# Layer 2's fifth product ahead of the second, and the pooled maximum scaled by ScalarE

## The diff under test

Two things are changed in attention and one in layer 2. From the fourth pair on (the last one alone and all mixed ones) the product of the three pooled maxima with the scale is a ScalarE activation ahead of the exponentials, where it was a VectorE operation; ScalarE then waits for its own write. In the mixed blocks the pooled reciprocals move from behind the third tile's maximum to behind the second's. In layer 2's steps TensorE runs p5 before p2, and VectorE makes w_sum before the first h_lo. For p5 the wait is now for four of the seven pieces of y_lo, and for p2 still for six.

```diff
--- before.py
+++ after.py
@@ -275,7 +275,7 @@
         xt_raw_ready, xt_hi_ready, xt_lo_ready = sem("xt_raw_ready"), sem("xt_hi_ready"), sem("xt_lo_ready")
         qT_copied, kT_copied = sem("qT_copied"), sem("kT_copied")
         qTs_ready, kTs_ready = sem("qTs_ready"), sem("kTs_ready")
-        max_p_ready, max_ready = sem("max_p_ready"), sem("max_ready")
+        max_p_ready, max_ready, max_scaled = sem("max_p_ready"), sem("max_ready"), sem("max_scaled")
         exp_done = sem("exp_done")
         eps_added, recip_ready = sem("eps_added"), sem("recip_ready")
         attn_ready = sem("attn_ready")
@@ -310,6 +310,18 @@
         def pooled_scale(u):
 
             return (HD ** -0.5 if isinstance(u, int) and u == 0 else 1.0) / FACTOR ** 2
+
+        def scaled_by_act(u):
+
+            return not isinstance(u, int) or u >= HALF_PAIRS - 1
+
+        def pooled_maxima(u, mode):
+
+            return u + 1 if mode == ALONE else 2 * u + 2 - HALF_PAIRS
+
+        def maxima(u, j):
+
+            return 2 * u + HALF_PAIRS - 1 + j if scaled_by_act(u) else 3 * u + j + 1
 
         def attnT_p_copies(u, mode):
 
@@ -779,16 +791,17 @@
                     pe.wait_ge(y_added, YS_LAYER1 - 3 + p)
                     bank_free(3, p)
                     product2(bank(BANK_B, p), weight_sum(S2, p), token_sum(T2_), True, False, p6_done)
-                pe.wait_ge(y_lo_ready, Y_PARTS * b + 6)
-                pe.wait_ge(wa_lo_ready, KC * (w + 1))
-                for p in range(PAIRS2):
-                    pe.wait_ge(p1_copied, PAIRS2 * (v + BLOCKS7) + p + 1)
-                    product2(bank(BANK_A, p), weights(0, 1, p), tokens(1, 0), False, True, p2_done)
+                pe.wait_ge(y_lo_ready, Y_PARTS * b + 4)
                 pe.wait_ge(s_lo_ready, 3 * (j + BLOCKS7) + 2)
                 for p in range(PAIRS2):
                     pe.wait_ge(y_added, YS_LAYER1 - 1 + p)
                     bank_free(2, p)
                     product2(bank(BANK_C, p), weight_sum(S1, p), token_sum(T1_), True, False, p5_done)
+                pe.wait_ge(y_lo_ready, Y_PARTS * b + 6)
+                pe.wait_ge(wa_lo_ready, KC * (w + 1))
+                for p in range(PAIRS2):
+                    pe.wait_ge(p1_copied, PAIRS2 * (v + BLOCKS7) + p + 1)
+                    product2(bank(BANK_A, p), weights(0, 1, p), tokens(1, 0), False, True, p2_done)
                 for p in range(PAIRS2):
                     pe.wait_ge(u2_ready, PAIRS2 * (v + BLOCKS7) + p + 1)
                     product2(bank(BANK_B, p), weights(1, 0, p), tokens(0, 1), False, False, p7_done)
@@ -916,7 +929,13 @@
 
             def exponentiate(u, j, mode):
 
-                act.wait_ge(max_ready, 3 * u + j + 1)
+                if j == 0 and scaled_by_act(u):
+                    act.wait_ge(max_p_ready, pooled_maxima(u, mode))
+                    nc.scalar.activation(neg_max[:, STATS[0]], neg_max[:, STATS[0]], ACT.Copy, scale=pooled_scale(u)
+                                         ).then_inc(max_scaled, 1)
+                    act.wait_ge(max_scaled, u + 2 - HALF_PAIRS)
+                else:
+                    act.wait_ge(max_ready, maxima(u, j))
                 if mode == ALONE and u > 0:
                     act.wait_ge(attn_turned, 3 * (u - 1) + j + 1)
                 out, width, scale = (attn_p, POOLED, pooled_scale(u)) if j == 0 else (attn, WIN, 1.0)
@@ -1268,8 +1287,8 @@
                 for at, bank, n in runs:
                     nc.vector.tensor_reduce(neg_max[:, at:at + n], psum[:, bank, 0:n * width].rearrange("p (t k) -> p t k", t=n),
                                             X, ALU.max, negate=True).then_inc(max_ready if j else max_p_ready, 1)
-                if j == 0:
-                    dve.wait_ge(max_p_ready, u + 1 if mode == ALONE else 2 * u + 2 - HALF_PAIRS)
+                if j == 0 and not scaled_by_act(u):
+                    dve.wait_ge(max_p_ready, pooled_maxima(u, mode))
                     nc.vector.tensor_scalar(neg_max[:, STATS[0]], neg_max[:, STATS[0]], pooled_scale(u), None,
                                             ALU.mult).then_inc(max_ready, 1)
 
@@ -1459,11 +1478,11 @@
                     nc.vector.tensor_tensor(u2_sum[:, p, 0:width], bank(BANK_B, p), p1_sum[:, p, 0:width], ALU.add
                                             ).then_inc(u2_ready, 1)
                 for p in range(PAIRS2):
-                    hidden_lo(0, 0, 0, p, BANK_A)
-                for p in range(PAIRS2):
                     dve.wait_ge(p5_done, PAIRS2 * (v + BLOCKS7) + p + 1)
                     nc.vector.tensor_tensor(w_sum[:, p, 0:width], bank(BANK_C, p), p1_sum[:, p, 0:width], ALU.add
                                             ).then_inc(w_ready, 1)
+                for p in range(PAIRS2):
+                    hidden_lo(0, 0, 0, p, BANK_A)
                 for p in range(PAIRS2):
                     dve.wait_ge(p7_done, PAIRS2 * (v + BLOCKS7) + p + 1)
                     dve.wait_ge(w_ready, PAIRS2 * (v + BLOCKS7) + p + 1)
@@ -1598,8 +1617,8 @@
                 between = {
                     0: [] if isinstance(i, int) else [(take_in, u)],
                     3: [(row_max, u, 0, MIXED)],
-                    4: [(row_max, u, 1, MIXED)],
-                    5: [(row_max, u, 2, MIXED), (reciprocals, u, 0)],
+                    4: [(row_max, u, 1, MIXED), (reciprocals, u, 0)],
+                    5: [(row_max, u, 2, MIXED)],
                     7: [(reciprocals, u, 1)],
                     9: [(reciprocals, u, 2), (copy_attnT_p, u, MIXED)],
                     14: [(add_outputs, u, MIXED, i)],
```

More of the change, by code:

```diff
@@ L781, in step2 @@
                     product2(bank(BANK_B, p), weight_sum(S2, p), token_sum(T2_), True, False, p6_done)
+                pe.wait_ge(y_lo_ready, Y_PARTS * b + 4)
+                pe.wait_ge(s_lo_ready, 3 * (j + BLOCKS7) + 2)
+                for p in range(PAIRS2):
+                    pe.wait_ge(y_added, YS_LAYER1 - 1 + p)
+                    bank_free(2, p)
+                    product2(bank(BANK_C, p), weight_sum(S1, p), token_sum(T1_), True, False, p5_done)
                 pe.wait_ge(y_lo_ready, Y_PARTS * b + 6)
@@ L786, in step2 @@
                     product2(bank(BANK_A, p), weights(0, 1, p), tokens(1, 0), False, True, p2_done)
-                pe.wait_ge(s_lo_ready, 3 * (j + BLOCKS7) + 2)
-                for p in range(PAIRS2):
-                    pe.wait_ge(y_added, YS_LAYER1 - 1 + p)
-                    bank_free(2, p)
-                    product2(bank(BANK_C, p), weight_sum(S1, p), token_sum(T1_), True, False, p5_done)
                 for p in range(PAIRS2):
```

## The program it belongs to

```python
def attn(q, k, v):                     # 2 x 8 heads, 576 tokens, 64 wide
    out_d = sm_attn(q_d, k_d, v_d)     # q, k, v averaged over 4 tokens
    out_up = np.repeat(out_d, 4, axis=2)
    scores = np.where(np.abs(pos[:, None] - pos[None, :]) < 4, scale * q @ k.T, -1e9)
    ...
    return out_up + out_local

def moe(x, w_in, w_out):               # layer 1: 1152 x 512, d_ff 2048
    h = x @ w_in
    return np.where(h > 0, h, np.exp(np.minimum(h, 0)) - 1) @ w_out

def moe2(x, domain_probs, w1, w2):     # layer 2: 4 experts, 1024 wide
    p = domain_probs / (domain_probs.sum(-1, keepdims=True) + 1e-09)
    for e in range(4):
        out += p[:, e:e + 1] * (np.maximum(x @ w1[e], 0.0) @ w2[e])
    return out
```

## Baseline

| | |
|---|---|
| time, median of 3 | 637.81 us |
| the profiled execution's own time | 637.67 us |
| its span in the profile | 635.9 us |
| TensorE matmuls busy | 627.0 us (99%) |
| VectorE / ScalarE / GpSimd busy | 350.3 / 284.2 / 323.1 us |
| chain that ended last | PE 94%, DVE 2%, POOL 2%, ACT 1% |
| granted TensorE clock | full (2.4 GHz) in all 40 slices |

### Profiler output for the unedited kernel

The page is one execution under the profiler, slowest core; times in us unless marked ns, Lnnn a source line. Parts: engine busy times, 40 slices in busy tenths (PEclk is TensorE's granted clock), DMA queues, the critical chain, the costliest instruction groups (busy, mean ns, idle before and its releaser), DMA issues.

```text
span 635.9 us, 13151 instructions
## 1 busy us (share of the span) xinstructions
PE 627.0 (99%) x4788; PEld 582.6 (92%) x4788; DVE 350.3 (55%) x787; ACT 284.2 (45%) x787; POOL 323.1 (51%) x278
## 2 busy tenths in 40 slices
PE   8999999999999999999999999999999999999998
PEld 5789999999999999989899899899899889989987
DVE  5966556464669767854365265255365355355352
ACT  5887565665768677543152152152142142242210
POOL 3785544444587999988065065064164163160200
PEclk9999999999999999999999999999999999999999
DMA  9873515151221322211011011022011021010012
GB/s 187 190 225 89 145 68 148 60 130 64 96 83 67 132 66 66 67 68 67 1 66 67 2 66 66 0 66 66 0 66 66 0 69 63 0 67 2 0 51 100
DMA packets 51636, 46.11 MB, mean 73 GB/s; under 512 B 31632, under 2 KB 34192, under 8 KB 51600
## 3 DMA queue, kind: packets, MB, share of 16 engines
q1 hardware_dynamic: 50416, 45.34, 24.2%
q10 hardware_dynamic: 1184, 0.30, 0.2%
HBM read 43.27 MB, written 2.36 MB: 72 GB/s over the span
## 4 chain that ended last, share of the span: by engine, by line
PE 94%; DVE 2%; POOL 2%; ACT 1%; issue 0%; DVEq 0%
PE psum L574 17%; PE psum L576 16%; PE psum L575 16%; PE psum L644 10%; PE psum L648 10%; PE psum L646 10%; PE psum L717 2%; PE psum L715 2%; PE psum L716 2%; POOL x_lo L1708 1%; PE psum L566 1%; PE psum L559 1%; PE psum L423 1%; PE psum L430 1%; PE psum L463 1%; PE psum L532 1%
## 5 line engine op out<-in xcount | busy, mean ns | idle before, releaser
L1692 POOL TENSOR_TENSOR wb_lo<-wb_raw,wb_hi 128x512 fp32r<-128x512 f32 x64 | 82.0, 1295 | 183.4 <-ACT wb_hi L959 183.4
L1500 DVE SCALAR_TENSOR_TENSOR o_acc<-psum,gate_now,o_acc 128x512 f32<-128x512 f32 (+1 forms) x73 | 54.2, 743 | 125.7 <-PE psum L576 125.4
L576 PE MATMUL psum<-wb_hi,h_lo 128*128 128x512 f32 (+1 forms) x292 | 113.0, 387 | 0.0
L575 PE MATMUL psum<-wb_lo,h_hi 128*128 128x512 f32 (+1 forms) x292 | 113.0, 387 | 0.0
L574 PE MATMUL psum<-wb_hi,h_hi 128*128 128x512 f32 (+1 forms) x292 | 112.7, 386 | 0.0
L1069 ACT ACTIVATE h_hi<-psum 128x320 fp32r<-128x320 f32 (+1 forms) x128 | 52.4, 412 | 87.5 <-DVE psum L1471 39.5
L1692 POOL TENSOR_TENSOR wa_lo<-wa_raw,wa_hi 128x512 fp32r<-128x512 f32 x60 | 77.5, 1315 | 16.5 <-ACT wa_hi L1000 16.5
L1075 ACT COPY sums<-psum 128x256 f32<-128x256 f32 (+1 forms) x32 | 12.8, 400 | 153.7 <-PE psum L648 153.7
L644 PE MATMUL psum<-x_hi,wa_hi 128*128 128x256 f32 (+2 forms) x228 | 67.3, 295 | 0.8 <-POOL x_lo L1708 0.8
L648 PE MATMUL psum<-x_hi,wa_lo 128*128 128x256 f32 (+2 forms) x228 | 67.4, 296 | 0.0
L646 PE MATMUL psum<-x_lo,wa_hi 128*128 128x256 f32 (+2 forms) x228 | 67.3, 295 | 0.0
(11 more groups left out here) (201 smaller groups left out, 1664.9 us busy)
## 6 DMA issues: line engine op xcount, KB each, us to landing
wa_raw<-in_moe_w_in SPq DMA_DIRECT2D x8, 1024.0 KB, 5.2
wb_raw<-in_moe_w_out SPq DMA_DIRECT2D x8, 1024.0 KB, 5.1
wa_raw<-in_moe_w SPq DMA_DIRECT2D x8, 1024.0 KB, 4.9
wb_raw<-in_moe_w SPq DMA_DIRECT2D x8, 1024.0 KB, 5.1
out<-o_acc SPq DMA_DIRECT2D x8, 256.0 KB, 2.0
v_win<-in_v SPq DMA_DIRECT2D x20, 80.0 KB, 3.6
q_in<-in_q SPq DMA_DIRECT2D x10, 144.0 KB, 4.3
v_in<-in_v SPq DMA_DIRECT2D x5, 288.0 KB
```

The source lines that it names most:

```text
L575: nc.tensor.matmul(bank_cols, w_hi(n), x_lo_(n), start=False, stop=False)
L576: last = nc.tensor.matmul(bank_cols, w_lo(n), x_hi_(n), start=False, stop=(n == chunks - 1))
L1500: nc.vector.scalar_tensor_tensor(o_acc[:, m, cols], psum[:, DOWN2_BANKS[(MT * half + m + n) % 2], cols], gate_now[:, m:m + 1], o_acc[:, m, ...
L1692: nc.gpsimd.tensor_tensor(lo[:, c, :], raw[:, c, :], hi[:, c, :].bitcast(F32), ALU.subtract).then_inc(lo_ready, 1)
```

## On the chip

Change in run time: -0.17%.

The changed kernel took 637.16 us (median of 21 runs; 636.72 to 639.3), the kernel before 638.34 us beside it (637.73 to 642.02, 21 runs): ratio 0.9983 with a 95% interval of 0.9977 to 0.9989, so 1.1 us less, within 0.7 to 1.5. The 637.81 us ahead of the prediction are the median of the first three of these 21, two of which are the lowest of all. Both profiled executions are single draws, 637.67 us before and 637.44 us after, and their difference of 0.2 us is not the effect of the change.

What follows compares the result with a forecast made beforehand. The prediction took TensorE to bound the kernel, with gains only where it stands still: 0.35 us in attention plus 1.04 us at layer 2's border, 1.4 us in sum, 637.81 to 636.4 us; range 635.8 to 637.1 us.

Steps and rivals of the forecast that it cites:

- the border in layer 2: Between layer 2's two token parts, TensorE's second product waits for GpSimd's x_lo; running the fifth first removes all 1.04 us.
- 0.35 us in the fourth pair: Attention alone: scaling on ScalarE starts the exponentials 0.3 to 0.5 us sooner; 0.35 us passes on to the last mix.
- No new wait: Layer 2 with p5 first: third and fourth products keep two products of cover, so no new TensorE wait was expected.
- the rest of layer 2, put at nothing: Layer 2 beyond the border: fifth product's weight sums ready over a us early next step, elsewhere assumed; no term in the sum.
- GpSimd's normalisations: End of attention alone: they might hold the last mix where it was, so only the border counts, 636.8 us; no separate chance.
- the starting level: Whole kernel: the time before the change, taken as 637.81 us, from which the forecast 1.4 us was subtracted.
- the mixed blocks cost nothing: Mixed blocks: 0.2 to 0.3 us more on ScalarE and reciprocals one step sooner should cost and give nothing.

## Looking back

### Why the prediction was right in its direction and wrong in its range

The prediction was 636.4 us, 635.8 to 637.1, from 1.04 us at the border in layer 2 and 0.35 us in the fourth pair, taken off 637.81 us. Measured were 637.16 us, and 1.1 us (0.7 to 1.5) less than the kernel before in runs beside it. The forecast difference of 1.4 us lies in that interval. By the measured ratio it is 0.17% less; more than 0.2% less had been given 0.55, within 0.2% 0.41.

**The main cause is the border in layer 2, as forecast.** TensorE used to stop at the second product there, whose x_lo (the lo part of the tokens) GpSimd was still making; now it runs the fifth product first, whose operands are ready. From GpSimd's first x_lo operation to the next down product (the one with the experts' output weights) it took 18.98 to 19.00 us in all six traces with the old order, and 17.95 and 17.93 us in the two with the new one. That is 1.04 to 1.06 us, which the gap in the trace before had shown: 0.94 us from when the next matmul was due to when it started, and 0.1 us for its slow successor. The new order alone, with attention untouched, made the kernel 0.9 us faster (ratio 0.9986, 0.9977 to 0.9994).

**"No new wait" held, but the rest of layer 2, put at nothing, cost 0.2 us.** In the rest of layer 2 TensorE waits for nothing in the trace, but each of the seven remaining steps on 256 columns (the smaller token part) takes TensorE 0.03 us longer from its first matmul to the down product: 9.99 us, in the traces with the old order 9.96. The steps of 320 columns are the same to 0.01 us. Seven times 0.03 are 0.21 us, and from the down product to the end of the span the two traces with the new order take 355.43 and 355.51 us, the six with the old one 355.18 to 355.25. The starts of the matmuls show it as a slightly wider spacing, not as a gap, and which operand or engine makes it is not known; it was not tried.

**The 0.35 us of the fourth pair were read from one trace, and are not shown in the time.** They rest on two steps. The first is that VectorE's scaling costs 0.74 us. In the five traces where VectorE scales the fourth pair it took 0.74, 0.69, 0.72, 0.45 and 0.17 us, as it fell against GpSimd's adds, and ScalarE got from the end of the pooled maximum to its copy of qT in 6.99, 6.94, 6.96, 6.71 and 6.47 us. In the three where ScalarE scales it was 6.61 to 6.63 us. So the change gives 0.3 to 0.4 us in three of the five cases, 0.1 us in one, and would cost about 0.15 us in the last (an estimate from these stretches).

The second is that the gain passes on to the last mix. The prediction feared that GpSimd's normalisations would hold it there; where it was held in a trace, it was by a load. ScalarE's first copy that rounds layer 1's weights stands ahead of the last copy of attention, and ScalarE waited for these weights 1.05 us in the unchanged kernel's second trace, 1.07 us with attention's part alone, and 0.96 us with the mixed blocks' part alone. In the other three traces with this load in its old place it didn't wait, among them the one the prediction was read from and that of the changed kernel, where the gain reached the last mix: 8.40 us from maximum to mix, before 8.79. The three that waited are executions of 640.99, 640.42 and 638.87 us, above the medians of their kernels (638.44, 638.19 and 638.39 us), so how often the load is a gate near the median is not shown. With the weights' load moved ahead of the fifth pair's, ScalarE no longer waited for weights, but TensorE waited 0.66 us for k_in, that pair's k, in one trace, and the time did not fall (ratios 1.0024 and 1.0017). With attention's part alone the kernel took 638.19 us against 638.21 (ratio 1.0002, 0.9991 to 1.0012); that excludes neither nothing nor the 0.35 us, and what this part is worth on average stays open.

**The step that failed is the starting level, which was taken from too few runs.** It is the largest error of the prediction, and without it the result is inside the range. The three times before the prediction had a median of 637.81 us; with 18 more beside the changed kernel the same kernel had 638.34 us, 0.53 more, and 638.21 and 638.18 us in sets of 35 and 23 runs. Taken off 638.34 us, the forecast 1.4 us gives 636.9 us, 0.2 us from the measured 637.16 us. The terms as measured are 1.04 us at the border, less 0.2 behind it, and 0 to 0.35 in attention. Taken off 638.34 us they give 637.15 to 637.5 us; taken off 637.81 us, 636.6 to 637.0 us, which is inside the range. As the result lies only 0.06 us above the range, the 0.2 us behind the border would have made the difference as well. The range of 635.8 to 637.1 us had no room for half a us of level, though its three runs alone spread over 0.7 us.

**That the mixed blocks cost nothing was right, as far as the runs can tell.** With the scaling moved only there the ratio was 1.0007 (0.9994 to 1.002), and TensorE took 224.85 us from the last mix to the border, before 224.97.

### What to carry to other kernels

When one engine waits for a tile that another is still making, look for work further down its own queue whose operands are ready. Here that work lasted 1.76 us, longer than the wait, and the wait's full 1.04 us, seen as late matmul starts, came back there, though 0.2 us were lost behind it. An operation that lasts far longer than its size suggests may owe that to where it falls against another engine, and this differs from execution to execution. Before passing a gain on down a chain, ask at each join what else arrives there and by how little it is early: a load that was in time by less than the spread of its landings is a gate in other executions, and one trace doesn't show it. Ask also for the level: with an effect of 0.2%, three runs of the kernel before are not a reference, and the ratio of runs taken side by side is.

### What the runs showed of the hardware

A VectorE operation on three numbers per partition took 0.17 us for the third pair, where GpSimd was idle. Where it began beside a GpSimd add in the fourth pair and took longer, it took 0.45 to 0.74 us, with its end within 0.03 us of that add's end. Trace of the kernel before, third pair:

```profile
22.28 0.17 DVE L1273 TENSOR_SCALAR neg_max<-neg_max 128x3 f32<-128x3 f32 x1
```

The Trainium skill, SBUF — State Buffer, section Who interferes with whom, has tensor_scalar among the VectorE operations that can take the port pair shared with GpSimd, and says that the one that comes second blocks until the first has finished. The traces agree: 0.74, 0.69, 0.72 and 0.45 us in the four traces where it began beside GpSimd's add, and 0.17 us in the one where it began 0.08 us ahead of the add, in the last 0.12 us that the profile gives to the add before. ScalarE's 0.21 us for the same work was the same beside GpSimd's add in all three traces that had it there.

After a wait for a late load TensorE's clock can fall for some microseconds, which here cost 1.4 to 2.9 us beside the wait. In the unchanged kernel's second trace TensorE had waited 1.71 us for the last mix; from within the slice of 39 to 40 us its granted clock was 0.50, which is 1.2 GHz, for 3 us, and the stretch from the last mix to the border took 226.4 us, against 224.85 to 225.04 in the five traces that kept the full clock. The kernel with attention's part alone did the same after a wait of 1.74 us (226.4 us). With the weights' load moved as well there were two waits of 0.66 us, the clock was low from 38 to 44 us, and the stretch took 227.9 us. The columns are the stretch, its length, busy time of PE, PEld, DVE, ACT and POOL with the number of instructions, the granted clock, the DMA's share and GB/s:

```profile
38.00:39.00 1.00, 0.42 (x7) 0.46 (x8) 0.00 (x0) 1.00 (x4) 0.87 (x1) 1.00 1.18 253
...
39.00:40.00 1.00, 1.00 (x46) 0.80 (x41) 0.96 (x1) 1.00 (x3) 0.80 (x2) 0.82 1.07 159
...
40.00:41.00 1.00, 1.00 (x13) 0.89 (x8) 0.34 (x2) 0.76 (x3) 1.00 (x1) 0.50 1.04 150
...
43.00:44.00 1.00, 1.00 (x9) 1.00 (x9) 0.67 (x2) 1.00 (x3) 1.00 (x1) 0.97 0.01 3
```

A wait of 1.67 us at the same place, in the kernel with the mixed blocks' part alone, was followed by no such fall:

```profile
39.00:40.00 1.00, 1.00 (x38) 0.94 (x29) 0.54 (x2) 0.95 (x3) 0.95 (x1) 1.00 1.21 143
40.00:41.00 1.00, 1.00 (x10) 1.00 (x9) 0.75 (x2) 0.55 (x2) 1.00 (x2) 1.00 1.04 152
```

What tells the two apart these traces don't show. The long executions of the experiments are those with a lower clock: where the mean granted clock was 0.997 or less they took 640.01 to 644.55 us, and none of the others took more than 639.58 us.
